# Deeper q, k and v buffers in an attention kernel, and w_out loaded and split later

### What does this kernel compute?

```python
scores = scale * np.matmul(q, k.transpose(0, 1, 3, 2))
keep = is_global | is_local                # 8 global keys, 96 local ones
scores = np.where(keep, scores + bias, -1e9)
a = softmax(scores)
x = reorder(np.matmul(a, v))               # [1536, 512]
h = x @ w_in                               # [1536, 1024]
x = layer_norm(h * softmax(h)) * g_ln @ w_out
h = x @ w_in2                              # [1536, 2048]
out = (np.maximum(h, 0) + alpha * np.minimum(h, 0)) @ w_out2
```

### What does the change do?

q and k get four buffers in place of two, v three. To make room, several tiles lie elsewhere. SyncE issues q and k of pair 1 before v of pair 0, and may run further ahead. The parts of w_in follow v of pairs 2 to 5, and all of w_out follows v of the last pair. GpSimd splits w_in in steps 7 to 18 (in place of 2 to 15), the first x in steps 19 and 21 (in place of 18 and 20), and all eight parts of w_out after the loop (before, one of them in step 17).

```diff
+    DEEP, V_DEEP = 4, 3
...
-        qT = at("qT", M2 + 12288, [P, 2, S])
-        sb = at("sb", M2 + 18432, [P, RING, 2, WIN])
-
-        vw = [at(f"vw{c}", M2 + 32768 + 12288 * c, [P, 2, TILES, 2, P]) for c in range(2)]
+        qT = at("qT", M2 + 12288, [P, DEEP, S])
+        sb = at("sb", M2 + 57344, [P, RING, 2, WIN])
+
+        vw = [[at(f"vw{c}_{n}", M2 + (32768 + 12288 * n if n < 2 else 0) + 6144 * c, [P, TILES, 2, P])
+               for n in range(V_DEEP)] for c in range(2)]
         pT0 = at("pT0", M1 + 45056, [P, 2, 2, 2, P])
+        pT1 = at("pT1", M1 + 40960, [P, 2, 2, 2, P])
...
-        kT = at("kT", WK + 10752, [P, 2, REG * (TILES + 1)])
-        pT1 = at("pT1", WK + 20480, [P, 2, 2, 2, P])
-        tab = at("tab", WK + 24576, [P, 3, TW])
+        kT = at("kT", WK + 10752, [P, DEEP, REG * (TILES + 1)])
+        tab = at("tab", M2 + 24576, [P, 3, TW])
...
             def load_qk(u):
-                par = u % 2
+                par = u % DEEP
 
-                wait(sp, s_done, PER_PAIR * (u - 1))
+                wait(sp, s_done, PER_PAIR * (u - DEEP + 1))
...
             def load_v(u):
-                par = u % 2
+                par = u % V_DEEP
 
-                wait(sp, pv_done, PER_PAIR * (u - 1))
+                wait(sp, pv_done, PER_PAIR * (u - V_DEEP + 1))
...
             sp.wait_ge(s_done, 1)
             sp.wait_ge(zeros_ready, 1)
+            load_qk(1)
             load_v(0)
-            load_qk(1)
             sp.dma_start(gcol[:, :], g_ln).then_inc(vec_in, 16)
             sp.dma_start(acol[:, :], alpha).then_inc(vec_in, 16)
-            load_weights(wi_raw, w_in, wi_in, 0)
-            for u in range(PAIRS - 1):
-                if u + 2 < PAIRS:
-                    load_qk(u + 2)
-                if u + 1 < PARTS:
-                    load_weights(wi_raw, w_in, wi_in, u + 1)
-                else:
-                    load_weights(wo_raw, w_out, wo_in, u + 1 - PARTS)
-                load_v(u + 1)
+            for u in range(1, PAIRS):
+                if u + 1 < PAIRS:
+                    load_qk(u + 1)
+                load_v(u)
+                if 2 <= u < 2 + PARTS:
+                    load_weights(wi_raw, w_in, wi_in, u - 2)
+            for n in range(PARTS):
+                load_weights(wo_raw, w_out, wo_in, n)
...
-                if n == 6:
+                if n == 4:
 
                     pool.wait_ge(pv_done, STEPS)
...
-            IN_AT = {2: 0, 4: 1, 6: 2, 8: 3, 10: 4, 12: 5, 14: 6, 15: 7}
-            OUT_AT = {17: 0}
-            X_AT = {18: 0, 20: 1}
+            IN_AT = {7: 0, 9: 1, 10: 2, 12: 3, 13: 4, 15: 5, 16: 6, 18: 7}
+            X_AT = {19: 0, 21: 1}
...
-                if m in OUT_AT:
-                    split_out(OUT_AT[m])
...
-            for n in range(len(OUT_AT), K1):
+            for n in range(K1):
                 split_out(n)
```

More of the change, by code:

```diff
@@ L155, in attention_then_two_mlps @@
         bias = at("bias", WK, [P, H, TW])
-        kT = at("kT", WK + 10752, [P, 2, REG * (TILES + 1)])
-        pT1 = at("pT1", WK + 20480, [P, 2, 2, 2, P])
-        tab = at("tab", WK + 24576, [P, 3, TW])
-        g_key_i = at("g_key_i", WK + 20480, [P, S], i32)
-        g_q, g_v, g_qT, g_kT, g_pT, g_p, g_key, g_glob, g_rel = (
+        kT = at("kT", WK + 10752, [P, DEEP, REG * (TILES + 1)])
+        tab = at("tab", M2 + 24576, [P, 3, TW])
+        g_q, g_v, g_qT, g_kT, g_pT, g_p, g_key, g_glob, g_rel, g_loc = (
             at(f"g_{name}", M1 + 32768 + 4 * S * n, [P, S])
[L163 to L166, removed]
+            for n, name in enumerate(("q", "v", "qT", "kT", "pT", "p", "key", "glob", "rel", "loc")))
+        g_dist, g_keep, g_fill = (at(f"g_{name}", XH + 4 * S * n, [P, S])
+                                  for n, name in enumerate(("dist", "keep", "fill")))
+        g_key_i = at("g_key_i", XH + 12 * S, [P, S], i32)
         lnh = at("lnh", WK, [P, K1, GT], f32r)
@@ L200, in attention_then_two_mlps @@
         first_in = [sem(f"first_in{m}") for m in range(PER_PAIR)]
-        qk_in = [sem("qk_in0"), sem("qk_in1")]
-        v_in = [sem("v_in0"), sem("v_in1")]
+        qk_in = [sem(f"qk_in{n}") for n in range(DEEP)]
+        v_in = [sem(f"v_in{n}") for n in range(V_DEEP)]
         wi_in, wo_in, w1_in, w2_in = ([sem(f"{w}_in{n}") for n in range(PARTS)] for w in ("wi", "wo", "w1", "w2"))
@@ L238, in regions @@
         def regions(u):
-            return kT[:, u % 2, REG:].rearrange("p (r c) -> p r c", c=REG)
+            return kT[:, u % DEEP, REG:].rearrange("p (r c) -> p r c", c=REG)
         block = ctx.enter_context(nc.Block())
@@ L261, in load_v @@
                     r = before // 2
-                    sp.dma_start(dst[0:r, par, 1:TILES, :, :], vu[HALF - r:HALF, 0:TILES - 1, :, :])\
+                    sp.dma_start(dst[par][0:r, 1:TILES, :, :], vu[HALF - r:HALF, 0:TILES - 1, :, :])\
                       .then_inc(v_in[par], 16)
-                    sp.dma_start(dst[r:r + GLOB // 2, par, :, :, :], glob).then_inc(v_in[par], 16)
-                    sp.dma_start(dst[r + GLOB // 2:ROWS, par, :, :, :], vu[0:cur // 2, :, :, :])\
+                    sp.dma_start(dst[par][r:r + GLOB // 2, :, :, :], glob).then_inc(v_in[par], 16)
+                    sp.dma_start(dst[par][r + GLOB // 2:ROWS, :, :, :], vu[0:cur // 2, :, :, :])\
                       .then_inc(v_in[par], 16)
@@ L349, in _ @@
             nc.gpsimd.memset(kT[:, :, 0:REG], 0.0)
-            for par in range(2):
+            for par in range(V_DEEP):
                 for dst, before in zip(vw, BEFORE):
-                    last = nc.gpsimd.memset(dst[0:before // 2, par, 0, :, :], 0.0)
+                    last = nc.gpsimd.memset(dst[par][0:before // 2, 0, :, :], 0.0)
             last.then_inc(zeros_ready, 1)
@@ L465, in scores @@
                 elif i0 == 0:
-                    pe.wait_ge(qk_in[par], 32 * ((u + 1) // 2))
+                    pe.wait_ge(qk_in[par], 32 * ((u if par == 0 else u + DEEP) // DEEP))
                 if i0 == 0:
@@ L496, in values @@
                 u = m // PER_PAIR
-                par = u % 2
+                par = u % V_DEEP
                 if m % PER_PAIR == 0:
-                    pe.wait_ge(v_in[par], 96 * (u // 2 + 1))
+                    pe.wait_ge(v_in[par], 96 * (u // V_DEEP + 1))
                 wait(pe, x_ready, m - 1)
@@ L510, in values @@
                                 last = nc.tensor.matmul(ops[m % 2][D * j:D * (j + 1), e, cols],
-                                                        vw[c][0:ROWS, par, i, j, D * h:D * (h + 1)],
+                                                        vw[c][par][0:ROWS, i, j, D * h:D * (h + 1)],
                                                         pT[0:ROWS, m % 2, e, j, cols], start=(h == 0), stop=(h == 1))
@@ L724, in glob_keys @@
                 else:
-                    act.wait_ge(qk_in[u % 2], 32 * ((u + 1) // 2))
+                    act.wait_ge(qk_in[u % DEEP], 32 * ((u if u % DEEP == 0 else u + DEEP) // DEEP))
                 nc.scalar.activation(regions(u)[:, :, 0:GLOB],
```

### What did one profiled run look like?

The page is one execution under the profiler, slowest core; times in us unless marked ns, Lnnn a source line. Parts: engine busy times, 40 slices in busy tenths (PEclk is TensorE's granted clock), DMA queues, the critical chain, the costliest instruction groups (busy, mean ns, idle before and its releaser), DMA issues.

```text
span 517.4 us, 8913 instructions
## 1 busy us (share of the span) xinstructions
PE 491.3 (95%) x3480; PEld 418.2 (81%) x3480; DVE 259.9 (50%) x690; ACT 142.2 (27%) x362; POOL 184.5 (36%) x261
## 2 busy tenths in 40 slices
PE   4587989999999999999999999999999999999997
PEld 4366767888989898998988888888888888888885
DVE  3576676676867566666254443433433434334331
ACT  1665656634242341423110010121100102101002
POOL 4567577599999202112399900000000000000000
PEclk8697897999999999999999999999999999999999
DMA  2997687306000000026200000002000002000002
GB/s 65 286 209 192 178 224 198 79 1 245 1 1 2 1 0 1 1 93 236 79 0 1 0 1 0 1 3 78 1 1 1 0 2 81 1 0 1 0 0 82
DMA packets 18223, 30.40 MB, mean 59 GB/s; under 512 B 1920, under 2 KB 8832, under 8 KB 18176
## 3 DMA queue, kind: packets, MB, share of 16 engines
q1 hardware_dynamic: 17216, 29.38, 19.4%
q10 hardware_dynamic: 960, 0.39, 0.3%
HBM read 26.62 MB, written 3.15 MB: 58 GB/s over the span
## 4 chain that ended last, share of the span: by engine, by line
PE 84%; DVE 5%; issue 4%; ACT 3%; DMA 2%; SPq 1%; DVEq 0%; ACTq 0%
PE bank L669 25%; PE bank L651 25%; PE bank L555 12%; PE bank L582 11%; PE bank L491 3%; PE bank L510 3%; PE bank L479 3%; ACT pr L698 2%; PE bank L567 2%; DMA kT<-in_k 1%; DVE den L994 1%; DMA lim_i<-in_n_global 1%; DVE pT L1002 1%; DVE stats L1048 1%; DVE solu L1041 1%
## 5 line engine op out<-in xcount | busy, mean ns | idle before, releaser
L1128 DVE TENSOR_SCALAR gw<-bank,acol 128x512 f32<-128x512 f32 x48 | 36.0, 750 | 158.5 <-PE bank L651 158.5
L847 ACT ACTIVATE gh<-gw 128x512 fp32r<-128x512 f32 x48 | 30.4, 633 | 216.3 <-DVE gw L1130 216.3
L651 PE MATMUL bank<-xh,w1h 128*128 128x512 f32 x192 | 74.9, 390 | 0.0
L651 PE MATMUL bank<-xh,w1l 128*128 128x512 f32 x192 | 74.7, 389 | 0.0
L651 PE MATMUL bank<-xl,w1h 128*128 128x512 f32 x192 | 74.7, 389 | 0.0
L669 PE MATMUL bank<-w2h,gh 128*128 128x512 f32 x192 | 74.7, 389 | 0.0
L669 PE MATMUL bank<-w2l,gh 128*128 128x512 f32 x192 | 74.7, 389 | 0.0
L669 PE MATMUL bank<-w2h,gl 128*128 128x512 f32 x192 | 74.7, 389 | 0.0
L582 PE MATMUL bank<-lnh,woh 128*128 128x256 f32 x192 | 54.4, 283 | 0.2 <-issue 0.2
L582 PE MATMUL bank<-lnh,wol 128*128 128x256 f32 x192 | 54.3, 283 | 0.0
L582 PE MATMUL bank<-lnl,woh 128*128 128x256 f32 x192 | 54.3, 283 | 0.0
(11 more groups left out here) (100 smaller groups left out, 843.2 us busy)
## 6 DMA issues: line engine op xcount, KB each, us to landing
w_raw<-in_moe_w_in SPq DMA_DIRECT2D x4, 1024.0 KB, 7.0
w_raw<-in_moe_w_out SPq DMA_DIRECT2D x4, 1024.0 KB, 10.2
vw<-in_v SPq DMA_DIRECT2D x8, 384.0 KB
out<-ostg SPq DMA_DIRECT2D x12, 256.0 KB, 2.1
qT<-in_q SPq DMA_DIRECT2D x7, 384.0 KB, 4.7
kT<-in_k SPq DMA_DIRECT2D x7, 384.0 KB, 6.0
wi_raw<-in_moe_w_in SPq DMA_DIRECT2D x4, 512.0 KB, 8.3
wo_raw<-in_moe_w_out SPq DMA_DIRECT2D x4, 512.0 KB, 5.7
```

Source lines behind the costliest of these rows:

```text
L651: last = nc.tensor.matmul(gps[n % 4], w[:, q, kk, P * c:P * (c + 1)], x, start=(kk == 0 and w is w1h and x is hi), stop=(kk == KD - 1 and ...
L847: nc.scalar.activation(gh[n % GRING][:, :], gw[:, n % 2, :], ACT.Copy).then_inc(gh_ready, 1)
L1128: nc.vector.tensor_scalar(dst, src, 0.0, acol[:, f:f + 1], ALU.min, ALU.mult).then_inc(gneg_done, 1)
```

### What were the times without the change?

| | |
|---|---|
| median of 3 runs | 518.51 us (518.43 to 518.87) |
| the profiled execution | 519.25 us, span 517.4 us |
| TensorE busy | 491.3 us, 95% of the span |
| GpSimd busy | 184.5 us, 36% |
| VectorE busy | 259.9 us, 50% |
| ScalarE busy | 142.2 us, 27% |
| mean granted clock of TensorE | 0.97 |
| stretch 20 to 40 us | TensorE busy 15.52 us, granted clock 0.87, DMA share 0.99 |
| stretch 40 to 60 us | TensorE busy 16.92 us, granted clock 0.74, DMA share 0.65 |
| stretch 60 to 80 us | TensorE busy 16.38 us, granted clock 1.00, DMA share 0.85 |
| stretch 80 to 100 us | TensorE busy 19.61 us, granted clock 0.83, DMA share 0.55 |
| stretch 100 to 120 us | TensorE busy 20.00 us, granted clock 1.00, DMA share 0.04 |

### What did the forecast say?

The attention loop, the first fifth, was taken to move the end one to one, with TensorE busy behind it. 518.5 - 1.2 (pair 1's wait) - 0.3 (splits) - 1.2 (clock) = 515.8 us, range 513.0 to 518.8.

### Did it help?

New time over old: 1.0204, so slower.

| | before | after |
|---|---|---|
| median of 4 runs | 518.47 us (517.72 to 518.87) | 528.31 us (527.31 to 530.67) |
| the profiled execution | 519.25 us, span 517.4 us | 528.73 us, span 526.9 us |
| mean granted clock of TensorE | 0.97 | 0.961 |

The kernel became slower: the ratio of the times is 1.0204 (1.0174 to 1.0234), 9.8 us.

What follows compares the result with a forecast made beforehand.

Steps and rivals of the forecast that it cites:

- Deeper buffers find no wait to remove from pair 2 on: Attention loop: ScalarE's global-key copies run straight behind the exponentials; only pair 1's waited for data, 1.17 us to save.
- The step that failed: Attention loop: inputs are hardly waited for; issuing k of pair 1 earlier takes away 1.17 us and no more.
- The step that was left out: GpSimd's splits in the loop: ten where eleven stood, 0.67 us less at most, likely about 0.3.
- The clock: TensorE in the attention loop: earlier steps with fewer pauses may avoid one half-speed step, counted as 1.2 us saved.
- The slower outcome that was named: Loop: denser splits make TensorE pause, adding a half-speed stretch of about 3 us: 520.0 us; chance of slower 0.14.
- The eighth w_out split runs after the loop, where GpSimd is not what TensorE waits for: After the attention loop: the split moved there does not hold up TensorE; no time was counted for it.

### Why was the prediction wrong?

515.8 us was forecast; the kernel took 528.3 us. The main cause: loads issued far ahead kept the DMA queues full, and TensorE ran out of instructions. With the early loads alone put back to their old order and waits (all but q and k of pair 1), the kernel took 521.8 us in place of 528.3 us. The second cause: GpSimd's second split of x into its high and low part, moved from step 20 to step 21, held up the first up-projection. With that alone put back the kernel took 525.1 us, and with both put back 519.8 us, 1.0022 (0.9994 to 1.005) of the kernel before.

- **"Deeper buffers find no wait to remove from pair 2 on": right.** The copies of the global keys wait for ScalarE's own exponentials, not for data. At pair 1 the wait went, and from the scores of step 2 to those of step 3 it took 8.23 us before and 6.95 us after, 1.28 us less; 1.17 us had been counted. That the sizes agree is partly luck: with the larger buffers alone and the loads in their old order it already took 7.43 us, as the first scores began later, so the new order accounts for about 0.5 us.
- **The step that failed: loads that nobody waits for were taken to cost nothing.** The sum had no term for them. Issued earlier, they kept the DMA queues full: from 12 to 60 us the DMA share rose from 0.81 to 0.97, while the rate stayed near 200 GB/s (209 before, 198 after). The median load of k landed 17.4 us after its issue in place of 6.0 us. In this backlog two 16 KB packets of the queue that carries instructions came late, and TensorE paused twice early in the 24 steps of the attention: 2.34 us in the middle of the products with v of step 1, and 4.00 us ahead of the transposes of step 5. Five observations carry this. The first pause lies inside a group of matmuls without any wait. Between the two pauses lie 125 matmuls with their 125 weight loads, 250 instructions, which is about what one 16 KB packet of instructions holds: the whole run has 3,480 matmuls with as many weight loads, and 30 such packets with 0.49 MB, 232 for each. With 16 more of the unused transposes that open TensorE's program, 32 instructions, both pauses moved by exactly 16 matmuls. With the loads issued as before both pauses were gone. And the packets' own times in the traces fit: in the changed kernel the two ran from 30.53 to 31.92 us and from 42.40 to 43.64 us, and TensorE went on 1.53 and 1.58 us after they ended, at 33.45 and 45.22 us. In the kernel before, which paused 0.77 us at the first place, it went on 1.51 us after its packet. With the loads issued as before, the two packets had ended at 29.51 and 33.30 us when TensorE came to these places at 32.07 and 39.48 us, and it did not stop. Here is the DMA view of the second pause alone, 41.2 to 45.2 us, in the changed kernel; its columns are packets, MB and their share of 16 engines:

```profile
DMA packets 780, 0.98 MB, mean 244 GB/s; under 512 B 41, under 2 KB 614, under 8 KB 778
...
q1 hardware_dynamic: 778, 0.95, 108.8%
q8 instruction: 1, 0.02, 1.9%
```

  One packet of instructions (queue 8) stands among 778 packets of data; it started at 42.40 us, when TensorE was already idle. The Trainium skill, "Runtime: NRT & Kernel Launch", section "Instruction fetch mechanics", says that instruction memory is refilled in blocks of 16 KiB, 256 instructions, by a DMA queue of the sequencer's own, and that the cost of crossing from one block to the next is "mostly hidden". The size of the packets and the distance of the pauses agree; that it is hidden does not hold here, with 4.00 us at one such place.
- **The step that was left out: a moved split was priced by its length only.** The forecast took 0.67 us for each split in a step and counted one split less; the distances of 3.12 and 3.80 us after show that this price was right. It did not ask what waits for the split. The first up-projection needs both x splits. The second ended at 104.81 us and TensorE went on at 104.96 us, after 1.88 us of waiting, and part of what followed ran at half speed: from the scores of step 22 to those of step 23 it took 9.34 us where it had been 5.61 us. With this split alone put back it took 6.23 us; with the loads alone put back it still took 9.26 us.
- **The clock: the sign was wrong.** Fewer half-speed steps had been expected, for 1.2 us. From 12 to 60 us the mean granted clock fell from 0.79 of full speed to 0.70, and the matmuls behind both early pauses ran at the lower of the two levels, 1.2 GHz (transposes 1.94 us in place of 1.11 us). The slower outcome that was named, 520.0 us by denser splits and the clock, had neither cause nor size right.
- **"The eighth w_out split runs after the loop, where GpSimd is not what TensorE waits for": right.** TensorE had no idle time of more than 0.2 us ahead of the w_out products after the change either.
- **Nothing was said of the longer clearing of the buffers.** With the buffers alone the first scores came 0.8 us later than in the kernel before, profiled on the same chip (13.2 against 12.4 us). 0.6 us of it lies in VectorE's first cast, which took 0.92 us in place of 0.17 us; it ended at 6.80 us, just after a GpSimd operation that ended at 6.78 us and that the longer clearing had put 0.74 us back. That the clearing is the cause is read from these rows, not shown by a run of its own. With the buffers alone the kernel took 1.0022 (0.9995 to 1.0049) of the time before, so the layout explains no more than half a per cent.

What stays open is where the late instruction packets waited: the traces show when a packet ran, not when it was asked for. In the changed kernel the second packet started 8.95 us after TensorE had passed the first place, with the loads issued as before 0.27 us after. Open is also what fills the 1.5 us between a packet's end and TensorE's next matmul.

### What carries over to other kernels?

Issue loads as far ahead as the work needs and no further: here loads that nobody waited for, landing 17 us after their issue, bought nothing and cost some 6 us, since the engines' own instructions come by DMA too. Where TensorE pauses inside a group of matmuls that has no wait, count the instructions to the next such pause and add a few at the front; if the pause moves, it is the instruction stream. When work is moved to a later step to thin out the early ones, look first for the reader of its last piece.

### What did the runs show of the hardware?

- TensorE can run dry of instructions in straight-line code: pauses of 2.34 and 4.00 us, and 4.97 us in the run with 16 more transposes at the start of TensorE's program, the first two some 250 instructions apart, while the DMA engines moved input data at a share near 1. The kernel before has the first of these places too, with 0.77 us at the same matmul. In nine pauses of this kind, 0.29 to 4.97 us long, in the first 50 us of five profiles, TensorE went on 1.3 to 1.9 us after a 16 KB instruction packet had ended.
- A busy DMA share alone does not make the pauses: with the loads issued as before the share from 12 to 60 us was still 0.95, and there were none. k then landed after 10.2 us in place of 17.4 us.
- The releaser that the profile infers can be wrong for such a pause: it named a normalisation of GpSimd, and 16 more transposes at the start moved the pause into the middle of the value matmuls.
